# Attention with a top-32 mask, a Fourier mixing layer and two MLPs: fifteen slots with two MLP units, an earlier second-batch chain, and eight groups' rows normalised by ScalarE

### Which function is being tuned?

```python
# attention: B, H, S, D = 4, 8, 576, 64
scores = (1 / sqrt(D)) * q @ k.T
kth = partition(scores, -32)[..., -32]
attn = softmax(where(scores >= kth, scores, -1e9))
x = (attn @ v)                      # heads side by side: (4, 576, 512)
# mixing and first MLP
u = x + real(fft(fft(x, axis=1), axis=2))
un = (u - mean(u)) / sqrt(var(u) + 1e-6)
x = u + relu(un @ w_ch1) @ w_ch2    # 512 -> 2048 -> 512
# second MLP, the same with a gain
xn = (x - mean(x)) / sqrt(var(x) + 1e-6) * g_ln
out = x + relu(xn @ w_ch1) @ w_ch2
```

### Which lines change?

`DOUBLE` now has fifteen slots where it had twelve: 45, 59, 71, 82 and 87 are new, and 86 and 90 are gone. So 126 units lie before slot 144 where 123 did, there are 243 slots where there were 246, and the groups behind the first start one to four slots earlier. For the second batch the GpSimd steps of the chain run in slots 73 to 75, two in each, where they ran in slots 74 to 77; its DFT pieces start at slot 76 where they started at 78; its combinations run after the pairs 40 to 42 where they ran after 42 to 44. The third batch's steps stay where they were. The groups 1 to 8 (19 chunks) were normalised by VectorE, all chunks of a group behind one pair; now ScalarE does this, one chunk per slot, six slots ahead of the group's start, as an activation with scale and bias. The bias (minus mean times reciprocal deviation) costs GpSimd two small operations per group.

```diff
-DOUBLE = (52, 66, 86, 90, 96, 101, 105, 111, 121, 126, 132, 138)
+DOUBLE = (45, 52, 59, 66, 71, 82, 87, 96, 101, 105, 111, 121, 126, 132, 138)
+def scaled_by_act(p):
+    return p > 0 and ready_pair(p) < PAIRS
+def scale_slot(p, j):
+    return START[p] - 6 + j
@@ piece_slot
-    return {1: 78, 2: 116, 3: 148}[b] + i // 2
+    return {1: 76, 2: 116, 3: 148}[b] + i // 2
@@ pool_slot
-    return NT * (b + 1) + 2 + ((0, 0, 1, 1, 2, 3)[i] if b == 1 else i)
+    return NT * (b + 1) + (1 + i // 2 if b == 1 else 2 + i)
@@ gpsimd, deviation(p)
+                if scaled_by_act(p):
+                    pool.wait_ge(s_rstd, p + 1)
+                    pool.tensor_tensor(shift[:, i], mv[:, i, 0], rs[:, i], ALU.mult).then_inc(s_shift, 1)
+                    pool.wait_ge(s_shift, 2 * p - 1)
+                    pool.tensor_scalar(shift[:, i], shift[:, i], -1.0, 1.0, ALU.mult, ALU.mult).then_inc(s_shift, 1)
@@ scalar
+            def normalise(p, j):
+                mlp, k = ORDER[p]
+                c = SETS[k][0] + j
+                i = CH * mlp + c
+                act.wait_ge(s_shift, 2 * p)
+                act.wait_ge(s_unT_ps, TURN0[p - 1] + min(j + 1, SIZE[p - 1]))
+                nc.scalar.activation(un[:, j, :], U[:, c, :], ACT.Identity, bias=shift[:, i:i + 1],
+                                     scale=rs[:, i:i + 1]).then_inc(s_un, 1)
@@ scalar, end of each slot
+                for p in range(GROUPS):
+                    for j in range(SIZE[p]):
+                        if scaled_by_act(p) and s == scale_slot(p, j):
+                            normalise(p, j)
@@ vector, behind pair n
-                        if n == NT // 2 * (b + 1) + 5 + b + j:
+                        if n == NT // 2 * (b + 1) + (4 if b == 1 else 7) + j:
                             combined(b, j)
-                    if p > 0 and n == ready_pair(p):
-                        for j in range(SIZE[p]):
-                            normalise(p, j)
```

More of the change, by code:

```diff
@@ L253, in build @@
         rs = sb("rs", [P, 2 * CH])
+        shift = sb("shift", [P, 2 * CH])
         uh, ul = sb("uh", [P, 2, KD, GW], f32r), sb("ul", [P, 2, KD, GW], f32r)
@@ L299, in build @@
         s_var = [sem("s_var0"), sem("s_var1")]
+        s_shift = sem("s_shift")
         s_veps, s_rstd, s_un, s_ung = sem("s_veps"), sem("s_rstd"), sem("s_un"), sem("s_ung")
```

### Where does the old version spend its time?

The page is one execution under the profiler, slowest core; times in us unless marked ns, Lnnn a source line. Parts: engine busy times, 40 slices in busy tenths (PEclk is TensorE's granted clock), DMA queues, the critical chain, the costliest instruction groups (busy, mean ns, idle before and its releaser), DMA issues.

```text
span 1362.8 us, 22760 instructions
## 1 busy us (share of the span) xinstructions
PE 1245.7 (91%) x7944; PEld 1019.1 (75%) x7944; DVE 1112.6 (82%) x2224; ACT 786.3 (58%) x1564; POOL 350.7 (26%) x308
## 2 busy tenths in 40 slices
PE   5776778999999699799998999999999999999999
PEld 3444444787777578688886888888689999999997
DVE  7999999899999997999899889976585454646453
ACT  4777765577776556576675557653444444444442
POOL 2444430122122242132344222322121121222210
PEclk9989988999999999999999999999999999999999
DMA  7999993566767647787795577763254343333342
GB/s 249 320 339 340 330 321 146 191 222 222 243 192 256 199 159 242 243 277 252 235 314 198 170 249 235 259 212 110 77 170 139 124 147 124 124 124 124 124 147 85
DMA packets 117395, 280.63 MB, mean 206 GB/s; under 512 B 29729, under 2 KB 29730, under 8 KB 117282
## 3 DMA queue, kind: packets, MB, share of 16 engines
q1 hardware_dynamic: 105522, 231.98, 51.5%
q10 hardware_dynamic: 10368, 42.47, 8.3%
q0 software_dynamic: 1392, 4.73, 1.0%
HBM read 235.87 MB, written 42.73 MB: 204 GB/s over the span
## 4 chain that ended last, share of the span: by engine, by line
PE 57%; DVE 35%; issue 5%; POOL 1%; ACT 1%; DMA 1%; SPq 0%; DVEq 0%; ACTq 0%; POOLq 0%
PE Big L735 23%; PE Big L718 15%; DVE top L1110 15%; DVE wk L1116 14%; PE Sp L718 7%; DVE ex L1123 3%; PE Tp L667 3%; PE Tp L689 2%; PE Sp L762 2%; PE Sp L774 1%; DVE st L1202 1%; PE Tp L794 1%; PE Big L762 1%; DMA sc<-sc_ahead 0%; PE Big L774 0%
## 5 line engine op out<-in xcount | busy, mean ns | idle before, releaser
L735 PE MATMUL Big<-wr,hh 128*128 128x512 f32 x1152 | 361.9, 395 | 0.0
L718 PE MATMUL Big<-uh,wr 128*128 128x256 f32 (+1 forms) x1384 | 315.5, 318 | 6.2 <-ACT hh L964 5.7
L1110 DVE MAX8 top<-wk 128x8 f32<-128x576 f32 x432 | 304.4, 746 | 0.0
L718 PEld LDWEIGHTS Big<-uh,wr 128*128 128x128 f32 x1384 | 233.3, 191 | 26.2 <-issue 16.2
L735 PEld LDWEIGHTS Big<-wr,hh 128*128 128x128 f32 x1152 | 217.7, 189 | 41.3
L735 PE MATMUL Big<-wr,hl 128*128 128x512 f32 x576 | 239.1, 415 | 3.6 <-DVE wr L1255 2.6
L500 POOL TENSOR_TENSOR hl<-hf,hh 128x256 fp32r<-128x256 f32 (+1 forms) x123 | 107.5, 874 | 454.5 <-ACT hh L964 454.4
L718 PE MATMUL Big<-ul,wr 128*128 128x256 f32 (+1 forms) x692 | 215.3, 311 | 0.0
L1116 DVE MATCH_REPLACE8 wk<-top,wk 128x576 f32<-128x576 f32 x288 | 211.5, 742 | 0.0
L667 PE MATMUL Tp<-ident,ex 128*128 128x128 f32 x720 | 117.3, 289 | 55.7 <-DVE ex L1123 50.5
L910 ACT ACTIVATE pT<-Tp 128x640 f32<-128x640 f32 x144 | 101.1, 702 | 108.0 <-PE Tp L667 107.8
(11 more groups left out here) (133 smaller groups left out, 1787.9 us busy)
## 6 DMA issues: line engine op xcount, KB each, us to landing
wf<-in_weights SPq DMA_DIRECT2D x206, 512.0 KB, 3.5
wr<-w_low SPq DMA_DIRECT2D x246, 256.0 KB, 4.2
sc<-in_weights SPq DMA_DIRECT2D x50, 512.0 KB, 3.2
sc<-sc_ahead ACTq DMA_DIRECT2D x36, 576.0 KB, 5.3
w_low<-wr SPq DMA_DIRECT2D x32, 512.0 KB, 6.5
sc_ahead<-U ACTq DMA_DIRECT2D x18, 576.0 KB, 5.2
sc_ahead<-un ACTq DMA_DIRECT2D x9, 576.0 KB, 4.1
sc_ahead<-yb ACTq DMA_DIRECT2D x9, 576.0 KB, 6.5
```

Of the source, the lines that this page charges most:

```text
L718: last = nc.tensor.matmul(hidden(n), a[:, kd * P:(kd + 1) * P], x[:, kd, 0:P * SIZE[p]], start=(kd == 0 and j == 0), stop=(kd == KD - 1 an ...
L735: last = nc.tensor.matmul(Ac[:, j, :], a[:, n % 2, j * P:(j + 1) * P], w, start=(f == 0 and m == 0), stop=(f == KF - 1 and m == 2))
L1110: nc.vector.max(top[:, s % RING, r, :], src).then_inc(s_top, 1)
```

### What were the times without the change?

| | |
|---|---|
| median of the runs | 1364.39 us |
| profiled execution, its own time | 1364.6 us |
| its span | 1362.8 us |
| TensorE (PE) busy | 1245.7 us, 91% |
| VectorE (DVE) busy | 1112.6 us, 82% |
| ScalarE (ACT) busy | 786.3 us, 58% |
| GpSimd (POOL) busy | 350.7 us, 26% |
| mean granted TensorE clock | 0.98 |
| units before slot 144 / slots in all | 123 / 246 |

### What happened to the run time?

About level: a run takes 0.2% less time than it did.

The changed kernel takes 1360.70 us where the kernel before takes 1363.95 us beside it: ratio 0.998, 95% interval 0.9971 to 0.9989. It is faster by about 3 us (1.5 to 4 by the interval); 16 were forecast. The profiled execution takes 1362.1 us, its span is 1360.3 us.

The account below looks back on a forecast made before the run. VectorE and TensorE were taken to share the limit up to about 920 us, TensorE alone behind the attention. Attention 3 to 4 us sooner plus 12 us from the last stage made 16 us: 1348 us, 8 in 10 between 1335 and 1361.

Parts of the forecast that it names:

- no matrix work is removed, only idle time can be filled: Whole kernel: the change removes no matrix work; it can only fill TensorE's idle time and shorten VectorE's list.
- VectorE's saving of 13.6 us, with 10 us of it given back: Attention: VectorE loses 19 normalisations, 10.4 us plus 3.2 us wait; some 10 us returns as TensorE waits, ending 3 to 4 us sooner.
- the stage behind the attention gives its 12 us: Last stage, TensorE alone the limit: three units moved into the attention shorten it by 3 x 4.1 = 12 us.
- The price of a unit: Behind the attention: a three-chunk unit is 21 matmuls; at 258 matmuls in 50 us it costs 4.1 us.
- The counterargument: At eight groups, ScalarE's normalisation and GpSimd's six steps in three slots stall TensorE 2 to 3 us each; about 1372 us.

### Why the gain was 3 us and not 16

**The main cause.** The forecast was the sum of two terms: the attention 3 to 4 us shorter, the stage behind it 12 us. In the traces the attention got 2.8 us longer (its last tile's copy at 923.0 us for 920.2) and the stage behind only 5.3 us shorter (437.3 for 442.6 us). Two things made that. First, the schedule itself is worth less than half of what was forecast, because TensorE is nearly full in both stages: three units moved into the attention went with 14.2 us more busy time there, its idle time fell by only 11.4 us, and at the boundary the move uncovered new waits. Second, of what was gained the new 144-byte table took back 3 to 4.5 us by the place where it stands: with nothing changed but the table put behind the other tensors, the changed kernel took 1356.62 us (ratio to before 0.9958, interval 0.9946 to 0.9970, where the change as made has 0.9980); and an unused tensor of that size at that place made the kernel before slower, 1367.60 us, ratio 1.0033 (1.0020 to 1.0046). Without the table's place the change gives about 6 us (0.42% of 1363).

**Right: no matrix work is removed, only idle time can be filled.** TensorE ran 7944 matmuls before and after. With the late doubled slots (slots with two units) 126, 132 and 138 taken out of the changed kernel the attention ended 10.7 us sooner, the rest took 8.2 us more, and the time was the same within the noise (ratio to before 0.9972, where the changed kernel has 0.9980): where TensorE is nearly full the place of a unit is nearly indifferent. With the early doubled slots 45, 59 and 71 taken out the kernel was some 5 us slower (ratio 1.0016): those stand where TensorE waits for VectorE.

**Wrong: VectorE's saving of 13.6 us, with 10 us of it given back.** This term made the attention 3 to 4 us shorter in the sum; it got 2.8 us longer. With 14.2 us more work in it, the attention could have ended 3 to 4 us sooner only if TensorE's idle time had fallen by some 18 us of its 37.0; it fell by 11.4. Work taken off VectorE counts only where TensorE waits for VectorE, and that was 21.9 us for the masked tile from 274 to 923 us, in 13 waits, not the whole stage. With the normalisation moved and the rest of the schedule as before, that wait went to 17.2 us and the attention ended 4.8 us sooner. A second reading agrees: the ratio of that kernel is 0.9996, that of the kernel before with only an unused tensor at the table's place 1.0033, and the two are 5 us apart, give or take 2. So the 13.6 us by themselves were worth 3 to 5 us, which is already all that the forecast kept with the three units in; the units and a chunk's transposes, which draw on the same idle time, then brought more work than there was idle time for them to fill. The parts overlap: the wait for the masked tile got shorter by 4.7 us with the normalisation alone, by 8.1 us with the slots and the chain alone, and by 11.6 us with the whole change (10.3 us left). The forecast took the windows in which VectorE is busy for 25.0 of 25 us (twelve of the thirty from 225 to 975 us) as windows that it sets, though in eight of the twelve TensorE too was busy for 23.5 us or more (25.0 us from 350 to 375 us).

**Wrong: the stage behind the attention gives its 12 us.** The price of a unit was right (4.1 us forecast, 4.17 us apart in the steady stretch), but where three units are 12.5 us the stage got only 5.3 us shorter. The missing 7.2 us:
- 3.3 us more idle time of TensorE (10.7 for 7.4 us). Of it 2.5 us is a wait for VectorE's fold of the last batch: with the groups there three slots earlier, the slots ahead of that fold hold units of a two-chunk group, so TensorE comes to the DFT pieces sooner than before. Another 2.0 us is a longer wait for the low parts of the weights, which VectorE makes for the units behind the attention (4.6 for 2.6 us), and two other waits got 1.2 us shorter. All three kernels with 126 units before slot 144 have both waits in this size, and all five with 123 units have no wait for the fold and 2.6 us for the weights. Why the second wait grows was not tried.
- about 1.7 us by the clock: granted 0.51, that is 1.2 GHz, from 949.0 to 952.4 us, just behind the wait for the fold; in the kernel before it was 1.00 over the first 60 us of this stage. With the table placed last the same wait of 2.5 us was followed by no such fall (1.00), so it does not come in every execution.
- 2.2 us by the slower pace of the units, 4.21 for 4.17 us: the lead shrank from 4.74 to 2.50 us over the last 80 units.

These sum to 7.2 us; the four transposes that left this stage too are not counted.

**The counterargument (ScalarE's and GpSimd's queues stall TensorE at each group).** It did not come: the kernel with the normalisation alone is no slower than before (ratio 0.9996), and neither is the one with the slots and GpSimd's six steps in three slots but VectorE's normalisation (1.0002). A trace of it is there: TensorE waits 5.5 us for ScalarE's copy of transposed rows, which came to 0.8 us before. But with the normalisation alone that wait is only 1.1 us, and with the slots and the chain alone 4.0 us, so most of it belongs to the slots, not to the moved operation.

**Left open.** Why the place of the operands matters, and which of the tensors behind the table it is, wasn't tried; only that it does is shown, by two kernels, one each way. The effect is 0.034 us for a three-chunk unit in the steady stretch and 0.028 us on the mean of the last 80; the two-chunk group in units 128 to 143 shows almost none of it. An estimate: with 46 more three-chunk units inside the attention, 126 at 0.028 us make 3.5 us, which is in the range of the 3 to 4.5 us of the medians. In the traces only the 2.2 us behind the attention can be read, since the attention's end varies by one or two microseconds between executions. The kernel with the normalisation alone and the one with the slots and chain alone were not run with the table placed last.

### What carries over to other kernels?

When two engines are both near full, read the waits of one for the other in the waits view before summing busy times: they are an upper bound of what relieving the other can give (here 21.9 us, of which 13.6 us less on VectorE brought 4.7 us), and a shared idle time is to be counted once. Work moved across a boundary is worth the idle time that it fills, and what it uncovers at the boundary (here the last batch's fold and the weights' low parts) has to be priced too. And a new small tensor is best placed so that the addresses of the others stay as they are: compare the period of a steady stretch before and after any change to the allocation, since a shift there is easily taken for an effect of the schedule. The kernel with the normalisation alone measured "no difference" while a real gain and the loss by placement cancelled.

### What did the runs show of the hardware?

The start addresses of the MLP's tensors in SBUF, TensorE's operands among them, changed TensorE's pace. Moving them by one 144-byte tensor took a steady unit of 21 matmuls (12 of 384 columns and 9 of 512) from 4.17 to 4.21 us, with TensorE shown busy throughout and nothing waited for; the kernel as a whole was slower by 0.33% (0.20 to 0.46). All six traces with a new tensor ahead of these operands have the slow pace, and the two without have the fast one. Most of it is in the first layer: from 1040 to 1340 us its matmuls start 176.2 ns apart on the mean where they were 174.0, and those of the second layer 232.3 where they were 231.9.

The Trainium skill ("TensorE: Matmul & The Clock Gate", section "Wait — 56ns, not 53.3ns?") puts back-to-back warm matmuls at N / 2.4 GHz plus about 2.5 ns; for 9216 columns and 21 matmuls that is an estimate of 3.89 us, and both paces measured here are above it, so the measurement decides: this kernel's mix of fp32r matmuls and weight loads does not reach that.
